# Loads of an attention stage put in another order, and four filler products taken out

## The edit

The output gates are loaded in six transfers, one for each chunk, chunk 0 where range 0 was, chunk 1 in group 2, and chunk c + 1 in groups 5, 9, 13 and 17. The third gate range is loaded in group 1, both halves on SyncE's queue. The pieces of `s_w1` begin in group 4 instead of group 0, and from group 20 on two go out per group. The rows `cum_of` of the first chunk are computed in two halves of four heads, and the first spread product waits for one half at a time. The products of ones in groups 0 to 3 are left out.

```diff
@@ -243,11 +243,10 @@
     def attention_sp(sp):
         load_gate(sp, 0, 0)
 
-        def load_o(phase):
-
-            lo, hi = PHASES[phase]
-            sp.dma_start(x[:, :, :].rearrange("p (b c) d -> p b (c d)", c=NC)[:, :, lo * DM:hi * DM],
-                         o_nat[:, :, lo:hi, :].rearrange("b p c d -> p b (c d)")).then_inc(sem(f"o_in{phase}"), 16)
+        def load_o(c):
+
+            sp.dma_start(x[:, :, :].rearrange("p (b c) d -> p b c d", c=NC)[:, :, c, :],
+                         o_nat[:, :, c, :].rearrange("b p d -> p b d")).then_inc(sem(f"o_in{c}"), 16)
 
         def load_queries(i):
 
@@ -274,8 +273,17 @@
         load_values(2)
         load_o(0)
         load_queries(3)
-        load_gate(sp, 0, 2)
         load_values(3)
+
+        def load_first_layer(piece):
+
+            e, k = piece // NK, piece % NK
+            k0, ks = KCH[k]
+            if e == NE // 2 and k == 0:
+                sp.wait_ge(sem("rows_split"), 6)
+                sp.wait_ge(sem("cols_turned"), 2)
+            dst = s_w1_t[e // 2][:, 2 * (e % 2) + k, :] if k < 2 else s_w1_t[e // 2][LOW * (e % 2):LOW * (e % 2) + ks, 4, :]
+            sp.dma_start(dst, s_w1[e, k0:k0 + ks, :]).then_inc(sem("s_w1_early"), 16)
 
         def load_gate_weights():
 
@@ -291,19 +299,18 @@
                     sp.wait_ge(sem("share_ready"), i + 1)
                 load_queries(i + SLOTS)
                 load_values(i + SLOTS)
-            if i == 0:
-                load_o(1)
+            if i == 1:
+                for j in range(2):
+                    load_gate(sp, j, 2)
             if i == 2:
                 load_gate_weights()
-            if i == 3:
-                load_o(2)
-            e, k = i // NK, i % NK
-            k0, ks = KCH[k]
-            if e == NE // 2 and k == 0:
-                sp.wait_ge(sem("rows_split"), 6)
-                sp.wait_ge(sem("cols_turned"), 2)
-            dst = s_w1_t[e // 2][:, 2 * (e % 2) + k, :] if k < 2 else s_w1_t[e // 2][LOW * (e % 2):LOW * (e % 2) + ks, 4, :]
-            sp.dma_start(dst, s_w1[e, k0:k0 + ks, :]).then_inc(sem("s_w1_early"), 16)
+                load_o(1)
+            if i >= 5 and i % B == 1 and i // B + 1 < NC:
+                load_o(i // B + 1)
+            if i >= B:
+                load_first_layer(i - B)
+            if i >= NG - B:
+                load_first_layer(i)
 
     def attention_pool(pool):
         pool.memset(ones[:, :], 1.0).then_inc(sem("ones_ready"), 1)
@@ -393,7 +400,7 @@
     def attention_act(act):
         def open_gate(i):
 
-            act.wait_ge(sem(f"o_in{over_phases(i // B)}"), 16)
+            act.wait_ge(sem(f"o_in{i // B}"), 16)
             o = x[:, tile_of(i), :]
             act.activation(o, o, ACT.Tanh, scale=0.5).then_inc(sem("gate_tanh"), 1)
             act.wait_ge(sem("gate_tanh"), i + 1)
@@ -477,7 +484,7 @@
             act.activation(eal[:, lo - 1:lo + 1, :], src[:, n * P:n * P + BH].rearrange("p (c h) -> p c h", h=BH // 2), ACT.Exp)\
                .then_inc(sem("eal_ready"), 1)
 
-        for phase in range(len(PHASES)):
+        for phase in range(2):
             load_gate(act, 1, phase)
         pick_batch(0)
         pick_batch(1)
@@ -530,12 +537,12 @@
 
             c = i // B
             pe.wait_ge(sem("batch_picked"), i + 1)
-            if i == 0:
-                pe.wait_ge(sem("cum_placed0"), 1)
-            elif i % B == 0:
+            if i > 0 and i % B == 0:
                 pe.wait_ge(sem("cum_placed"), c)
             for a in range(2):
-                if i >= 1:
+                if i == 0:
+                    pe.wait_ge(sem("cum_placed0"), a + 1)
+                else:
                     pe.wait_ge(sem("exp_ready"), 2 * (i - 1) + a + 1)
                 pe.matmul(ps_cum[a], a_one[i % 2][:, :], cum_of[c % 2][:, a * PAIRS:(a + 1) * PAIRS, :],
                           start=True, stop=True).then_inc(sem("cum_spread"), 1)
@@ -665,8 +672,6 @@
             if i == B:
                 pe.wait_ge(sem("ea_ready"), 1)
                 pe.wait_ge(sem("eal_ready"), 1)
-            if i < B:
-                keep_busy(pe, 1, bank[4])
             across(i)
             if i == 9:
                 pe.wait_ge(sem("exp_ready"), 2 * (i + 3))
@@ -813,8 +818,10 @@
         rows_of_biases(0)
         dve.wait_ge(sem("rows_split"), 2)
         dve.wait_ge(sem("head_masked"), 1)
-        dve.tensor_tensor(cum_of[0][:, :, :], m_rows[:, 0:T].bitcast(F32).unsqueeze(1).to_broadcast([P, H, T]),
-                          head_mask[:, :].unsqueeze(2).to_broadcast([P, H, T]), ALU.mult).then_inc(sem("cum_placed0"), 1)
+        for a in range(2):
+            half = slice(a * PAIRS, (a + 1) * PAIRS)
+            dve.tensor_tensor(cum_of[0][:, half, :], m_rows[:, 0:T].bitcast(F32).unsqueeze(1).to_broadcast([P, PAIRS, T]),
+                              head_mask[:, half].unsqueeze(2).to_broadcast([P, PAIRS, T]), ALU.mult).then_inc(sem("cum_placed0"), 1)
 
         def weigh(i):
```

## The computation

```python
# 1. mLSTM attention: B, H, S, D = 4, 8, 768, 40, for every step t of S
m_new = np.maximum(f_gate[:, :, t] + m, i_gate[:, :, t])
f_stab = np.exp(f_gate[:, :, t] + m - m_new)
i_stab = np.exp(i_gate[:, :, t] - m_new)
C = f_stab[..., None, None] * C + i_stab[..., None, None] * np.einsum('bhd,bhe->bhde', vt, kt)
n = f_stab[..., None] * n + i_stab[..., None] * kt
y[:, :, t] = sigmoid(o_gate[:, :, t]) * (C @ qt) / np.maximum(np.abs(n . qt), 1.0)
# 2. soft mixture: x (3072 x 320), 8 experts of 4 slots, F = 1024
slot_input = softmax_over_tokens(x @ phi).T @ x
slot_out[e] = np.maximum(slot_input[e] @ w1[e], 0.0) @ w2[e]
x = softmax_over_slots(x @ phi) @ slot_out
# 3. second mixture: P = exp(x @ w_gate), 8 rounds of row and column scaling
out += P[:, e:e + 1] * (np.maximum(x @ w1[e], 0.0) @ w2[e])      # for every expert e
```

## Baseline

| what | before |
|---|---|
| time, median of 3 runs (lowest to highest) | 986.59 us (985.78 to 986.62) |
| the profiled execution's own time | 983.16 us |
| its span in the profile | 981.5 us |
| PE busy | 963.6 us (98%) |
| DVE busy | 521.7 us (53%) |
| ACT busy | 350.5 us (36%) |
| POOL busy | 175.6 us (18%) |
| DMA queue of the loads and stores | 70.94 MB, 23.0% of 16 engines' span |

### One profiled run, no edit

How to read it: one execution, slowest core, us unless ns; L and a number is a source line. 1 busy time by engine, 2 the same in 40 slices (tenths; PEclk the granted TensorE clock), 3 DMA queues, 4 the chain that set the end, 5 groups by cost and what they waited for, 6 DMA issues and landing times.

```text
span 981.5 us, 19463 instructions
## 1 busy us (share of the span) xinstructions
PE 963.6 (98%) x7347; PEld 904.8 (92%) x7347; DVE 521.7 (53%) x1067; ACT 350.5 (36%) x753; POOL 175.6 (18%) x162
## 2 busy tenths in 40 slices
PE   8899999999999999999999999999999999999998
PEld 4678876588999999999999999999999999999997
DVE  6699866155564444545444444444444444444544
ACT  4566651232333333333333333333333333333332
POOL 4578742302023100210030003000300030000000
PEclk9899999999999999999999999999999999999999
DMA  6887779980002000200020002000200010000111
GB/s 190 244 264 228 228 230 371 307 251 1 1 1 75 2 0 0 76 1 0 1 75 0 0 0 75 0 0 0 75 0 0 10 64 0 0 0 22 40 40 61
DMA packets 23967, 71.97 MB, mean 73 GB/s; under 512 B 3632, under 2 KB 7984, under 8 KB 21872
## 3 DMA queue, kind: packets, MB, share of 16 engines
q1 hardware_dynamic: 23488, 70.94, 23.0%
q10 hardware_dynamic: 432, 0.39, 0.2%
HBM read 63.72 MB, written 3.93 MB: 69 GB/s over the span
## 4 chain that ended last, share of the span: by engine, by line
PE 93%; DMA 4%; SPq 1%; DVE 1%; POOL 0%; issue 0%; ACT 0%; DVEq 0%; POOLq 0%
PE bank L964 23%; PE bank L962 23%; PE bank L963 23%; PE bank L952 9%; DMA qk<-in_qk_t 4%; PE bank L553 2%; PE bank L607 2%; PE bank L597 2%; PE bank L1215 1%; PE bank L615 1%; PE bank L1175 1%; PE bank L1194 1%; PE bank L525 1%; PE bank L568 1%; PE bank L540 1%; PE bank L1205 1%
## 5 line engine op out<-in xcount | busy, mean ns | idle before, releaser
L976 DVE SCALAR_TENSOR_TENSOR h_lo<-bank,h_hi 128x384 fp32r<-128x384 f32 x512 | 285.5, 558 | 365.9 <-ACT h_hi L971 365.6
L963 PE MATMUL bank<-w_lo,h_hi 128*128 128x320 f32 x1536 | 474.7, 309 | 0.0
L964 PE MATMUL bank<-w_hi,h_lo 128*128 128x320 f32 x1536 | 474.1, 309 | 0.0
L962 PE MATMUL bank<-w_hi,h_hi 128*128 128x320 f32 x1536 | 474.1, 309 | 0.0
L971 ACT ACTIVATE h_hi<-bank 128x384 fp32r<-128x384 f32 x512 | 251.3, 491 | 509.5 <-PE bank L952 509.5
L962 PEld LDWEIGHTS bank<-w_hi,h_hi 128*128 128x128 f32 x1536 | 288.8, 188 | 0.0
L964 PEld LDWEIGHTS bank<-w_hi,h_lo 128*128 128x128 f32 x1536 | 288.3, 188 | 0.0
L963 PEld LDWEIGHTS bank<-w_lo,h_hi 128*128 128x128 f32 x1536 | 288.3, 188 | 0.0
L952 PE MATMUL bank<-cT,a_buf 128*128 (+1 forms) x512 | 174.1, 340 | 0.0
L952 PEld LDWEIGHTS bank<-cT,a_buf 128*128 128x128 f32 x512 | 96.3, 188 | 3.9 <-issue 3.8
L1482 POOL CAST w_hi<-raw 128x2560 fp32r<-128x2560 f32 x6 | 13.9, 2322 | 452.5 <-DMA raw<-in_m_w 452.5
(11 more groups left out here) (181 smaller groups left out, 544.2 us busy)
## 6 DMA issues: line engine op xcount, KB each, us to landing
s_w<-in_s_w SPq DMA_DIRECT2D x8, 1280.0 KB, 7.3
raw<-in_m_w SPq DMA_DIRECT2D x8, 1280.0 KB, 5.7
nat<-in_nat SPq DMA_DIRECT2D x24, 372.0 KB, 7.2
s_w<-in_s_w SPq DMA_DIRECT2D x16, 512.0 KB, 8.2
m_w<-in_m_w SPq DMA_DIRECT2D x8, 1024.0 KB, 15.1
qk<-in_qk_t SPq DMA_DIRECT2D x48, 160.0 KB
out<-acc SPq DMA_DIRECT2D x8, 480.0 KB, 2.8
s_w<-in_s_w SPq DMA_DIRECT2D x8, 256.0 KB, 8.0
```

The source lines that it names most:

```text
L962: pe.matmul(dst, h_hi[j % HBUF][:, cols], w2_hi[par][:, j, :], start=j == 0, stop=False)
L963: pe.matmul(dst, h_hi[j % HBUF][:, cols], w2_lo[par][:, j, :], start=False, stop=False)
L964: last = pe.matmul(dst, h_lo[j % HBUF][:, cols], w2_hi[par][:, j, :], start=False, stop=j == FJ - 1)
L976: dve.scalar_tensor_tensor(h_lo[j % HBUF][:, :], bank[6 + j % 2][:, 0:TB], 0.0, h_hi[j % HBUF][:, :].bitcast(F32), ALU.max, ALU.subtract). ...
```

## Forecast, written ahead of the run

Late queries were taken to bound the first groups: waits 5.8, clock 3.4 and a product 1.05 us, 10.3 at most; VectorE's 5.6 us idle limited this to 5 us, with 0.5 us given for later loads: 982 us, between 977 and 986.5.

## Measured

New time over old: 0.9943, so faster.

| what | before | after |
|---|---|---|
| time, median | 986.61 us | 979.96 us (six runs, 976.33 to 987.77) |
| ratio after to before | | 0.9943, 95% interval 0.9917 to 0.9970 |
| span of the profiled execution | 981.5 us | 986.1 us |

The change makes the kernel 0.57% faster. The ratio compares the means of the runs, 980.60 and 986.28 us, the latter without one run of before that took 3309.73 us; the medians differ by 0.67%. The profiled execution after the change is the longest of its six (987.77 us), so its span is above that of before although the kernel is faster; what it shows of the attention groups is of use all the same, and where it lost its time is part of the answer.

A forecast was written before the change was run, and what follows sets the result against it.

The forecast's parts named there:

- The second and third waits for queries vanish: First groups, to 60 us: of three query transfers (10.38, 15.11, 13.39 us), the waits for the last two vanish or nearly so.
- 2,176 KB of queue time, 8.8 us: Load queue ahead of the second query transfer: gates, expert weights and gate range taken off, 8.8 us at 254 GB/s.
- The first wait loses under 1 us: First long query transfer: its wait shrinks by under 1 us, because only 192 KB of what moves competes with it.
- the first rows in halves: Row product of the first chunk: halves start the first exponentials earlier, but the first queue wait covers that.
- VectorE idles only 5.6 us, so the gain is about 5 us: Groups between 35 and 60 us: VectorE, the next limit, idles 5.6 us, so they close up little more; 5 us taken.
- The half-clock stretch, 3.4 us, goes: After the wait for queries: ten us at a granted clock of 0.66, costing up to 3.4 us, counted as possible gain.
- a product of ones, 1.05 us, goes: Chain of the first groups: one product of ones stands on it, 1.05 us counted as possible gain.
- strongest way to the slower side: First four groups without products of ones: clock falls earlier and longer, 6.8 us against 4 gained, near 989 us; slower 0.12.
- What comes back later is small: After the first groups: deferred chunks have three groups to land; four more expert-weight pieces behind the last group loads, 0.5 us.

## Looking back

### Why the prediction was right, and where its sum was wrong

In this part a group starts when TensorE begins its products of `wts` with `nat`; group 23 is the last.

**The direction and the time.** Forecast were 982 us, between 977 and 986.5; measured were 979.96 us, 0.57% less than before (interval 0.30% to 0.83%). The main cause of the measured outcome is the new order of the loads in the first groups. With that order and the four products of ones kept, the kernel takes 976.69 us, 0.86% less than before; with the products left out and the loads as before, it takes 985.97 us, no different from before. Of the order, the output gates weigh most: a range of 1,280 KB no longer goes into the queue in group 0 ahead of loads that are needed sooner. With the products kept and the output gates alone put back into ranges it takes 982.09 us. That the forecast came near is in part luck. It took 5 us for the whole; the order by itself was worth 8.5 us (by the ratio) to 9.5 us (by the medians), and leaving out the products, counted as a small gain, took some 3 us of that back.

**"The second and third waits for queries vanish."** Right. TensorE waited 5.8 us for queries before and 0 after, and value loads land in 6.2 us instead of 12.8 us in the first 60 us.

**"2,176 KB of queue time, 8.8 us."** The sum took every byte that leaves the front as equal, and that step failed in its parts. The 512 KB of first-layer weights in it, and the 1,280 KB of such weights of the next three groups, bought nothing measurable: with them back in place, and the rest of the change kept, the kernel took 980.26 us. With the last gate range back among the first loads, and the products kept, every group started about 0.9 us later and the kernel took 978.47 us, no measurable difference from 976.69 us by the ratios to before (0.9911 and 0.9914). The 1,280 KB of output gates were the most: 5.4 us by the medians, 4.0 us by the ratios, each taken to runs of the kernel before on the same chip. In their old place they make late what is issued next; with the gate range moved behind them, it landed 10.57 us after its issue and VectorE waited 6.3 us for it, until 39.3 us, though the queries were on time. In the kernel before, where the gate range was issued first, it was the queries that were late; that the output gates alone made them so isn't shown. The whole order of loads with the products kept is worth 986.19 - 976.69 = 9.5 us; what is left of that, some 3 to 5 us, isn't assigned: the first-layer weights, the halves in which the first rows are computed, and the parts acting together weren't tried one by one with the products in.

**"The first wait loses under 1 us."** Slightly too little: the wait that this transfer caused was 1.10 us in the trace before, and all of it went. Group 1 starts at 21.37 us with the products of ones kept, against 23.66 us before; group 0 already starts 1.12 us earlier (16.38 against 17.50 us). With the last gate range back in its place both are 0.9 us later again, so the first rows in halves, which the sum put at nothing, bring at most 0.2 us.

**"VectorE idles only 5.6 us, so the gain is about 5 us."** Group 7 came 6.9 us earlier, and 8.95 us earlier with the products of ones kept. The idle time was read from 35 us on, and the groups had already gained before that: group 3 starts at 33.12 us instead of 35.54 us, and at 32.43 us with the products kept. From group 3 to group 7 they gained another 4.5 us, 5.8 us with the products kept, so for its own stretch the bound was well read.

**"The half-clock stretch, 3.4 us, goes; a product of ones, 1.05 us, goes."** The first is the wrong step that mattered, the second has the wrong sign. The old stretch went, and new ones came at 25 and 61 us. In the first 150 us the four profiled kernels without the products have two, two, three and three low-clock stretches; of the four with them, before has one and the one with the output gates back in ranges has one, each after a wait for a transfer, and the other two have none. Group 3 starts 33.12 - 19.81 = 13.31 us after group 1 without the products of ones and 32.43 - 21.37 = 11.06 us after it with them; from 56.76 us, the next two groups take 15.05 us without and, from 54.69 us, 12.15 us with them. So the lead of 8.2 us at the last group shrinks to 3.2 us in the profiled execution. By medians leaving them out costs 979.96 - 976.69 = 3.3 us; the intervals of the two ratios, 0.9917 to 0.9970 and 0.9886 to 0.9942, overlap, so by the times alone it isn't clear of the spread. The clock granted over whole executions says the same as the traces: with the products and the output gates by chunk it is 0.997 on average in twelve runs (0.995 to 0.998), with the products left out of the new order 0.994 in 24 runs (0.988 to 0.997; the change, and the change with the first-layer weights early or the subtraction in pieces). That difference of 0.0033 is some 3.2 us of 980 us, an estimate, as much as lies between the medians. With the loads in the old order the clock fell too, from 0.9925 on average (23 runs) to 0.9905 (12 runs), but the time stayed. The prediction named this as its strongest way to the slower side, with 6.8 us and a net loss; it happened at about half that price.

**"What comes back later is small."** Right for the loads: TensorE waits for neither layer's weights. But two losses after the groups weren't foreseen. One is the low clock at 195 us, which costs the profiled execution some 3.4 us (an estimate from the granted clock). Such a stretch, worth 1.7 or 3.4 us by the same estimate, stands between 190 and 203 us in the profiled executions of all six kernels with the new order, whole or in part, at the end of a block of 24 narrow products (128x8) of TensorE or just behind it; in the two with the old order the clock is 1.00 there. The other is an overlap: VectorE's scaling of `prob` took 5.49 us instead of 0.36 us, because GpSimd's 5.67 us subtraction had begun 0.39 us before it. The next TensorE block of that stage started 2.8 us later than before (224.36 against 221.53 us) where the one ahead was 0.2 us earlier, and the block itself took 4.48 instead of 2.71 us at a low clock. With the subtraction cut into eight, the product that met it lost 0.08 us. The change didn't make this overlap; it moved the two instructions against each other. With the subtraction whole, five of the seven profiled kernels have one, with and without the change: the product took 5.84 us with the first-layer weights early, 4.66 us with the products of ones kept and the gate range early, 1.67 us with only the products left out, and 1.67 us in the new order with the products kept. In the last of these TensorE was busy all the while, so the overlap there cost TensorE no wait, against the 3.0 us of the change.

What stays open: why the clock fell at 61 us without the products, which are 30 us earlier. With and without them TensorE is busy for 3.3 us of the 5 us from 55 to 60 us (3.27 and 3.29), and of these two kernels it fell in one only. Nor is it shown why it falls between 190 and 203 us with the new order, each kernel's trace being of one execution.

### What to carry to other kernels

On a queue that is full, count what was issued ahead of a needed load and when each of those is needed itself; split the large transfer that is needed latest and send each part a few groups before its use. Filler products on TensorE are judged by the clock of the groups behind them, not by their own time, and each half of a change is timed without the other. When one engine's schedule moves, look for long GpSimd and VectorE instructions with SBUF inputs that now overlap; cutting the long one kept the wait at 0.08 us here, though a gain in the kernel's time wasn't shown. A forecast that comes out right can hide two wrong terms that cancel.

### What the runs showed of the hardware

A VectorE product of two SBUF tensors waits for a GpSimd subtraction of two SBUF tensors to end as a whole. It took 5.49 us instead of 0.36 us when it started 0.39 us after the subtraction, 5.84 us when it started 0.02 us after it, 4.66 us after 1.25 us, 1.67 us after 4.26 us, and each time ended 0.21 us after the subtraction; it took 0.44 us when the subtraction was in eight pieces. GpSimd's cast of one SBUF tensor holds it too: in the kernel with only the products of ones taken out, such a product started inside the cast, took 1.67 us, and ended 0.21 us after it.

```profile
220.33 2.33 POOL L1065 CAST w_hi<-raw 128x2560 fp32r<-128x2560 f32 x1 [24.08 <-DMA raw<-in_m_w]
```

```profile
221.20 1.67 DVE L1387 TENSOR_TENSOR prob<-prob,psum_rows 128x192 f32<-128x192 f32 x1
```

A reciprocal that started 0.07 us into the subtraction took 0.29 us, as the reciprocal before the same product does in the profile before (0.29 us). The Trainium skill, page "SBUF — State Buffer", section "Who interferes with whom", says that a VectorE instruction with two SBUF inputs contends with a GpSimd instruction that reads SBUF; the traces agree (5.49 us instead of 0.36 us). The Trainium skill, same page, section "SBUF: two separate sides", says of the ports the two engines share that whichever of such instructions starts first holds them for the whole instruction; the five products that end 0.21 us after GpSimd's instruction bear that out.

TensorE's granted clock fell to 0.50, the 1.2 GHz level, at 25 us after five us with 2.37 us busy (0.88 in that slice), and stayed at 1.00, the 2.4 GHz level, in the kernel with 4.24 us busy there. With the loads in the new order, the kernel with four products that nobody reads, 1.05 us each, was 3.3 us shorter by the medians than without them; with the loads in the old order there was no difference (986.19 and 985.97 us).
